# Slot loop: turns behind three of eight groups, row gathers at the head of a step, the last slot's entries read early

## What was changed

Three parts. The turns inside the result products stand behind three of the eight groups, where they stood behind four; the signal `y_half` is still given behind the fourth. GpSimd asks for the rows of slot `t + 2` at the head of step `t`, where it asked for those of slot `t + 3` behind the low parts of the hidden values. The two table entries for the last slot are read beside the slots' number, ahead of the loop, where they were read directly ahead of that slot's result products.

```diff
--- before.py
+++ after.py
@@ -812,10 +812,9 @@
 
             def slot_step(t):
                 if 1 < t < SLOTS - 1:
+                    gather(t + 2)
                     low_rows(t + 1)
                 low_hidden(t)
-                if t < SLOTS - 2:
-                    gather(t + 3)
                 if t == 1:
                     pool.wait_ge(tab_done, 2)
                 scatter(t - 1)
@@ -834,7 +833,7 @@
                     for r in range(2):
 
                         pool.wait_ge(y_stored[r], 16 * ((t + 2 - r) // 2))
-                        pool.wait_ge(xs_in[r], 16 * ((min(t + 4, SLOTS + 1) - 1 + r) // 2))
+                        pool.wait_ge(xs_in[r], 16 * ((min(t + 3, SLOTS + 1) - 1 + r) // 2))
 
 
         @block.tensor
@@ -1243,7 +1242,7 @@
                 return pe.value_load(tab[0:1, row, bass.ds(t, 1)],
                                      min_val=lo, max_val=hi)
 
-            def products(o, left_h, left_l, parts, at, ready=None, half_done=None):
+            def products(o, left_h, left_l, parts, at, ready=None, half_done=None, between=None):
 
                 for c in range(parts):
                     if ready is not None and c % (parts // HB) == 0:
@@ -1255,7 +1254,13 @@
                     mm = pe.matmul(o, left_l[:, c, :], w_h, start=False, stop=(c == parts - 1))
                     if half_done is not None and c == parts // 2 - 1:
                         half_done(mm)
+                    if between is not None and c == parts // 2 - 2:
+                        between()
                 return mm
+
+            def entries(row, t, least):
+
+                return entry(1, t, 0, 1), entry(row, t, least, PIECES * E)
 
             def hidden(t):
                 part = entry(1, t, 0, 1)
@@ -1279,21 +1284,18 @@
                         mm = pe.transpose(ps[:, HT_B + m, c * P:(c + 1) * P], hs[:, col:col + P], ident[:, :])
                     mm.then_inc(h_turned, 1)
 
-            def results(t, between=None, bank=Y_B):
+            def results(t, between=None, bank=Y_B, read=None):
 
                 def half_done(mm):
                     mm.then_inc(y_half, 1)
-                    if between is not None:
-                        between()
-
-                part = entry(1, t, 0, 1)
-                split = entry(3, t, PIECES, PIECES * E)
+
+                part, split = read or entries(3, t, PIECES)
                 pe.wait_ge(e_split, split)
                 if bank == Y_B:
                     need(pe, y_out, t)
 
                 products(ps[:, bank, :], hsTh, hsTl, FK, lambda c, low=0: part * W2_STRIDE + (W2P[0] // 4 + low + c * DM),
-                         lambda m: pe.wait_ge(h_split, HB * t + m + 1), half_done).then_inc(y_done, 1)
+                         lambda m: pe.wait_ge(h_split, HB * t + m + 1), half_done, between).then_inc(y_done, 1)
 
             def slot_step(t, r_next):
 
@@ -1323,6 +1325,7 @@
             turn_rows(2, 0)
             slots = pe.value_load(counts[0:1, 1:2], min_val=NT, max_val=SLOTS)
             last = pe.value_load(counts[0:1, 2:3], min_val=NT - 1, max_val=SLOTS - 1)
+            latest = entries(3, last, PIECES)
             pe.wait_ge(sel_done, 2)
             for t in range(NT):
                 mm = pe.matmul(ps[:, SCALE_B, 0:2 * SCOLS], ohlo[:, t, :],
@@ -1339,7 +1342,7 @@
                     slot_step(2 * j, 1)
                     with pe.If(slots > 2 * j + 1):
                         slot_step(2 * j + 1, 0)
-            results(last, bank=LAST_Y_B)
+            results(last, bank=LAST_Y_B, read=latest)
 
 
 
```

## The computation

```python
def _moe2_ref(x, w_gate, w_output_gate, w1, w2):   # x 1536x512, 8 experts, w1 512x1024, w2 1024x512
    logits = x @ w_gate
    e_idx = np.argmax(logits, axis=1)
    ...
    for e in range(E):
        mask = e_idx == e
        if not mask.any():
            continue
        h = np.maximum(x[mask] @ w1[e], 0.0)
        ye = h @ w2[e]
        out[mask] = gate_w[mask, None] * eom[mask, e, None] * ye
```

## Where the time went without the edit

| what | value |
|---|---|
| median of 3 runs | 573.02 us |
| lowest, highest | 571.25, 573.18 us |
| profiled execution, its span | 572.11 us, 570.3 us |
| mean granted TensorE clock | 0.996 |
| TensorE busy, share of the span | 553.3 us, 97% |
| VectorE, ScalarE, GpSimd busy | 221.7, 212.8, 209.2 us |

### Its profile

The page is one execution under the profiler, slowest core; times in us unless marked ns, Lnnn a source line. Parts: engine busy times, 40 slices in busy tenths (PEclk is TensorE's granted clock), DMA queues, the critical chain, the costliest instruction groups (busy, mean ns, idle before and its releaser), DMA issues.

```text
span 570.3 us, 9963 instructions
## 1 busy us (share of the span) xinstructions
PE 553.3 (97%) x3614; PEld 486.5 (85%) x3615; DVE 221.7 (39%) x449; ACT 212.8 (37%) x400; POOL 209.2 (37%) x184
## 2 busy tenths in 40 slices
PE   8899999999999999999999999999999999999994
PEld 7468988999999888999999988888788878888883
DVE  4695465544457222223623242226758041500000
ACT  4586443444345111232222234240233433333441
POOL 6636543223665100021341307000236454644453
PEclk9999999999999999999999999999999999999998
DMA  9999942211541201021212024301247232211111
GB/s 210 211 218 229 206 106 57 58 39 38 185 130 60 89 37 38 19 75 38 72 58 75 2 76 164 110 20 38 77 161 270 102 114 70 74 62 49 37 38 39
DMA packets 86714, 53.43 MB, mean 94 GB/s; under 512 B 46479, under 2 KB 77199, under 8 KB 86672
## 3 DMA queue, kind: packets, MB, share of 16 engines
q1 hardware_dynamic: 84352, 45.52, 30.4%
q0 software_dynamic: 2320, 7.34, 4.0%
HBM read 46.56 MB, written 6.55 MB: 93 GB/s over the span
## 4 chain that ended last, share of the span: by engine, by line
PE 90%; SPq 2%; DVE 2%; ACT 1%; issue 1%; POOL 1%; DMA 1%; ACTq 0%; POOLq 0%
PE ps L957 12%; PE ps L959 12%; PE ps L958 12%; PE ps L1253 8%; PE ps L1255 7%; PE ps L1254 7%; PE ps L975 6%; PE ps L977 6%; PE ps L976 6%; PE ps L897 2%; PE ps L846 2%; PE ps L1279 2%; PE ps L884 2%; PE ps L870 1%; DMA vraw<-in_v 1%
## 5 line engine op out<-in xcount | busy, mean ns | idle before, releaser
L957 PE MATMUL ps<-xTh,wh 128*128 128x384 f32 x384 | 131.6, 343 | 0.0
L959 PE MATMUL ps<-xTh,wl 128*128 128x384 f32 x384 | 128.7, 335 | 0.0
L958 PE MATMUL ps<-xTl,wh 128*128 128x384 f32 x384 | 128.4, 334 | 0.0
L713 POOL TENSOR_TENSOR wl<-wraw,wh 128x1024 fp32r<-128x1024 f32 x24 | 59.0, 2459 | 169.3 <-ACT wh L1415 169.3
L957 PEld LDWEIGHTS ps<-xTh,wh 128*128 128x128 f32 x384 | 72.1, 188 | 1.7 <-DVE u L1751 0.6
L958 PEld LDWEIGHTS ps<-xTl,wh 128*128 128x128 f32 x384 | 72.2, 188 | 0.0
L959 PEld LDWEIGHTS ps<-xTh,wl 128*128 128x128 f32 x384 | 72.1, 188 | 0.0
L1428 ACT ACTIVATE th<-ps 128x384 f32<-128x384 f32 x48 | 23.5, 490 | 94.6 <-PE ps L959 94.6
L975 PE MATMUL ps<-woh,ah 128*128 128x512 f32 x144 | 56.9, 395 | 0.6 <-DVE acts L1760 0.6
L977 PE MATMUL ps<-woh,al 128*128 128x512 f32 x144 | 56.2, 390 | 0.0
L976 PE MATMUL ps<-wol,ah 128*128 128x512 f32 x144 | 56.1, 389 | 0.0
(11 more groups left out here) (240 smaller groups left out, 896.9 us busy)
## 6 DMA issues: line engine op xcount, KB each, us to landing
staged<-in_moe_w SPq DMA_DIRECT2D x24, 512.0 KB, 4.3
wraw<-in_moe_w_gate SPq DMA_DIRECT2D x24, 256.0 KB, 3.0
wraw<-in_moe_w_val SPq DMA_DIRECT2D x24, 256.0 KB, 3.4
vw<-in_v SPq DMA_DIRECT2D x20, 192.0 KB, 5.3
kraw<-in_k SPq DMA_DIRECT2D x12, 256.0 KB, 5.0
qraw<-in_q SPq DMA_DIRECT2D x12, 256.0 KB, 5.6
vraw<-in_v SPq DMA_DIRECT2D x6, 512.0 KB, 6.4
woraw<-in_moe_w_out SPq DMA_DIRECT2D x12, 256.0 KB, 4.5
```

Source lines behind the costliest of these rows:

```text
L713: pool.tensor_tensor(wl[:, r, :, :], wraw[:, r, :, :], wh[:, r, :, :].bitcast(F32), ALU.subtract)\
L957: pe.matmul(o, wh[:, n % 2, part, col], xTh[b][:, t, tok], start=(t == 0), stop=False)
L958: pe.matmul(o, wh[:, n % 2, part, col], xTl[b][:, t, tok], start=False, stop=False)
L959: mm = pe.matmul(o, wl[:, n % 2, part, col], xTh[b][:, t, tok], start=False, stop=(t == KT - 1))
```

## On the chip

The kernel needs nearly the same time, 0.29% less.

| | before | after |
|---|---|---|
| median | 572.07 us (6 runs) | 570.45 us (6 runs) |
| lowest, highest | 571.25, 573.18 us | 569.92, 571.5 us |
| ratio, 95% interval | | 0.9971 (0.9958 to 0.9984) |
| span of the profiled execution | 570.3 us | 568.8 us |

The kernel after is 0.29% faster, 1.6 us. In the comparisons further down three executions took 915 to 1475 us, and they are left out of the ratios and ranges (the medians, over all executions, move by at most 0.08 us without them). The ratios are worked out from the single executions, so they can differ a little from the quotient of two medians.

A forecast was written before the change was run, and what follows sets the result against it. TensorE was taken to bound the slot loop, with only two waits for GpSimd's low parts to win: 0.6 + 1.0 = 1.6 us, 573.0 - 1.6 = 571.4 us, range 570.0 to 573.2.

The forecast's parts named there:

- The tail's size: Last slot's result products: earlier low part and absent table reads let the second half begin earlier; the end wins 1.0 us.
- the gap inside the loop: TensorE's wait for GpSimd's low part of the rows, slowed beside VectorE's splitting; earlier turns remove it, 0.6 us.
- The gather: Moving GpSimd's request for rows puts 1 us into its 4.8 us idle ahead of the low rows; not on the path.
- The way to the other side: Slot loop: two more live registers, or turns meeting unrectified hidden values, cost each of 11 steps 0.3 us; about 575 us.

The follow-up runs named there:

- the gather alone: Kernel before with only GpSimd's request for rows moved to the head of the step, for slot t + 2: 572.34 us, ratio 1.0002.

## Review

### Why the prediction was right, and which of its steps was mis-sized

**The result.** The forecast was 1.6 us less, 571.4 us from a time before of 573.0 us, "within half a per cent" with a chance of 0.77. Measured were 570.45 us against 572.07 us, ratio 0.9971 (0.9958 to 0.9984), 1.6 us less. That the absolute time lies 0.95 us under the forecast comes from the kernel before, which took 573.02 us as the median of three runs and 572.07 of six.

**The main cause: the last slot's result products are done about 1 us earlier.** From the first hidden product of slot 12 to the start of the last scaling of results, the kernel before takes 19.32 us and the kernel after 18.35 us. Every kernel with both the early entries and the early turns shows 18.34 or 18.35, and every kernel with neither and the turns behind four groups 19.25 to 19.32. With VectorE's splitting of later weights cut to 16 of 1024 columns in both, so that their loops took the same (122.61 and 122.60 us), the two kernels still lay 0.85 us apart in the median and 0.95 us in this interval. So about 1 us of the 1.6 has a shown cause; the rest has not, as the next but one paragraph tells.

**The tail's size was right, and its reason too.** The prediction had two things hold these products, GpSimd's low part and, behind it, two table reads of TensorE's sequencer, and had the second half then wait for a low part that hangs on the end of the products before. It gave 1.0 us; 0.97 were measured. The kernel after shows that new limit: the low part ends at 558.57 us and the second half begins at 558.71. From the first hidden product of slot 12 the second half began 16.40 us later in the kernel before and 15.30 us later in the kernel after; the forecast had 15.3. The shares: with the entries alone the tail gets 0.82 us shorter, with the turns alone 0.40, with both 0.97. They do not add up, as each uncovers the other and then the second half's low part.

**The step that was mis-sized: 0.6 us for the gap inside the loop, booked as if every execution had it.** The mechanism was right for the traced execution. In it, in the kernel before, a GpSimd subtraction took 2.74 in place of 1.29 us beside VectorE's splitting, the step took 13.05 in place of 12.24 us, and with the small gaps of other steps the loop was 1.15 us longer than after. The 0.6 us were the idle time behind the modelled end of a matmul's record; by starts the step lost 0.8 us, and the small gaps were not booked at all. With the turns behind five of eight groups the long step was there again, the loop took 124.15 us and the kernel was 0.44% slower. But three other kernels with the turns behind four groups and full splitting (the early entries alone, the gather alone, the whole change with the turns put back) showed no long step in their one profile, and their loops took 122.58 to 122.67 us. Taking nearly all of the splitting away from the later slots left the kernel before at 0.9999 of its time (0.9988 to 1.0011). By that run the collisions are worth between nothing and about 0.7 us in the median, and not a sure 0.6. One comparison points the other way: with the turns alone the kernel took 0.9979 of its time (0.9968 to 0.999), about 1.2 us less, and its tail explains only 0.40 of them. With the turns behind two groups it took 0.9985 (0.9973 to 0.9997), 0.9 us less, and there the tail, 0.83 us shorter, explains nearly all. So the size of this term stays open, and that the total came out at 1.6 us is in part luck: the intervals are as wide as the term, and in the two traced executions loop and tail gave 2.12 us, of which a later start of the slots and a longer step from slot 1 to 2, with no part of the change shown to be their cause, took 0.63 back.

**The gather was rightly put at nothing.** Alone it gave 1.0002 (0.9989 to 1.0015): its 1 us of GpSimd stands in idle time in either place, and what it could cost or give is at most about 0.9 us by this interval.

**The way to the other side did not come.** Steps without a delay take 12.24 to 12.25 us before and after. Two more values kept through the loop cost nothing that shows, and the profile after lists no wait at the turns for hidden values.

**What stays open.** With the whole change less the early turns the ratio was 0.9985 (0.9974 to 0.9995), against 0.9971 (0.9958 to 0.9984) for the whole change. The difference is 0.8 us, of which the tails of the two explain 18.52 - 18.35 = 0.17 us. The rest may be long steps in untraced executions or chance; the intervals overlap. A step between slots 1 and 2 takes 8.36 to 8.39 us in some kernels and 8.52 to 8.55 us in others, and none of the three parts goes with it: the longer one stands in the profiles of the gather alone, the entries alone and the whole change, and even in the kernel before with the splitting cut, the shorter one in the whole change with the turns put back. What sets it is not known. Nor is the cause of the spread of 1.3 to 3 us between runs of one kernel.

### What to carry to other kernels

Where an engine's last piece of work waits, look for a second wait behind the one that the profile names: here GpSimd was named, and reads of the engine's own sequencer ended last, so either cure alone gave less than the pair, and the third wait behind them set the limit. Values that a sequencer needs behind a loop can be read ahead of it: here the two reads cost 0.82 us behind the loop, and ahead of it no cost shows. A gap that comes from two engines meeting on the same resource can hang on hundredths of a microsecond (here two cases that began within 0.04 us of each other went opposite ways); one profile says that it can happen and not how often, so book such a term with a probability, not in full.

### What the runs showed of the hardware

- Two GpSimd subtractions of the same shape, started 0.22 and 0.23 us into a VectorE cast of 0.69 us, took 2.74 and 1.62 us: in the first VectorE's next subtraction of 1.22 us went ahead, in the second it had to wait and took 2.33 us.
- Two table reads cost nothing inside the loop and cost time behind it, where no matmul of the step is left to run beside them. Inside the loop of the kernel before a pair of reads at 533.1 and 533.9 us left no gap in TensorE's matmuls. Behind the loop the reads start at 555.7 and 556.6 us and the last check behind them at 557.2, and that cost 0.82 us. In the kernel with the turns one group earlier the same reads started at 554.4 and 555.3 us, 0.37 us earlier against the start of the step (11.44 in place of 11.81 us for the first). That fits a sequencer that runs ahead of the matmuls; what holds it back, and how far it runs, no run shows.
- A hidden product that waited for the low part of its rows began 0.26 us behind that subtraction's end, so a low part has to be there a little ahead of its reader. With the turns behind five groups one subtraction, not stretched (518.23 + 1.29 = 519.52 us), ended 0.26 us ahead of the first hidden product at 519.78; that one came 0.27 us behind the matmul before it, and the next matmul 0.34 us behind that, where 0.23 is the rule. Another (530.58 + 1.30 = 531.88 us) ended 0.29 us ahead of the product at 532.17, and it began 0.23 us behind the matmul before it. Delays of this kind make the steps of 12.26 to 12.39 us in that kernel:

```profile
518.23 1.29 POOL L789 TENSOR_TENSOR xsTl<-xsraw,xsTh 128x512 fp32r<-128x512 f32 x1 [5.47 <-ACT xsTh L1606]
...
519.51 0.40 PE L1255 MATMUL ps<-arena,hsTl 128*128 x1
519.78 0.49 PE L1253 MATMUL ps<-arena,xsTh 128*128 x1
...
520.12 0.39 PE L1254 MATMUL ps<-arena,xsTh 128*128 x1
...
530.58 1.30 POOL L789 TENSOR_TENSOR xsTl<-xsraw,xsTh 128x512 fp32r<-128x512 f32 x1 [5.47 <-ACT xsTh L1606]
...
531.94 0.40 PE L1255 MATMUL ps<-arena,hsTl 128*128 x1
532.17 0.39 PE L1253 MATMUL ps<-arena,xsTh 128*128 x1
```
